# Moving the key-value products of a linear-attention block beside its output's products

**Trace summary.** One profiled execution on the slowest core, in us unless ns is written; L12 is line 12 of the kernel. 1 busy time (PEld: TensorE's weight loads), 2 busy tenths in 40 slices (PEclk: granted clock), 3 DMA queues, 4 the chain that ended last, 5 costly groups with the idle time before them and its releaser, 6 DMA issues.

```text
span 906.7 us, 20378 instructions
## 1 busy us (share of the span) xinstructions
PE 891.0 (98%) x8784; PEld 868.8 (96%) x8784; DVE 429.1 (47%) x637; ACT 319.8 (35%) x505; POOL 221.6 (24%) x167
## 2 busy tenths in 40 slices
PE   5899999999999999999999999999999999999998
PEld 4799999999999999999999999999999999999998
DVE  6985555555554555555436633333333333323332
ACT  3643233232333332333336633323333333333332
POOL 4783334333333333334325800000000000000000
PEclk9999999999999999999999999999999999999999
DMA  7622121221211121212412401101101100110000
GB/s 244 242 86 76 48 66 58 67 66 56 80 48 66 48 66 59 65 48 65 138 45 87 141 1 36 35 1 36 36 1 36 36 23 15 37 35 1 18 19 18
DMA packets 23994, 53.28 MB, mean 59 GB/s; under 512 B 2656, under 2 KB 3040, under 8 KB 23904
## 3 DMA queue, kind: packets, MB, share of 16 engines
q1 hardware_dynamic: 23904, 51.98, 17.5%
HBM read 42.53 MB, written 9.44 MB: 57 GB/s over the span
## 4 chain that ended last, share of the span: by engine, by line
PE 96%; DVE 2%; issue 1%; ACT 0%; DVEq 0%
PE hid L607 44%; PE acc L627 43%; PE att L679 4%; PE att L656 3%; PE att L666 1%; PE att L643 1%; DVE h_t L437 0%; DVE wi_lo L524 0%; PE acc L656 0%; DVE qk_in L456 0%; DVE hid L501 0%; DVE g_t L450 0%; DVE score L464 0%; PE acc L643 0%; ACT act_v L332 0%
## 5 line engine op out<-in xcount | busy, mean ns | idle before, releaser
L607 PE MATMUL hid<-x_hi,wi_hi 128*128 128x256 f32 x1152 | 325.2, 282 | 4.9 <-DVE wi_lo L524 3.5
L627 PE MATMUL acc<-g_hi,wo_hi 128*128 128x256 f32 x1152 | 319.7, 278 | 0.0
L607 PE MATMUL hid<-x_hi,wi_lo 128*128 128x256 f32 x1152 | 318.6, 277 | 0.0
L607 PE MATMUL hid<-x_lo,wi_hi 128*128 128x256 f32 x1152 | 318.5, 277 | 0.0
L627 PE MATMUL acc<-g_lo,wo_hi 128*128 128x256 f32 x1152 | 318.1, 276 | 0.0
L627 PE MATMUL acc<-g_hi,wo_lo 128*128 128x256 f32 x1152 | 318.0, 276 | 0.0
L607 PEld LDWEIGHTS hid<-x_hi,wi_hi 128*128 128x128 f32 x1152 | 216.2, 188 | 13.6 <-issue 9.8
L627 PEld LDWEIGHTS acc<-g_hi,wo_hi 128*128 128x128 f32 x1152 | 216.3, 188 | 0.2 <-DVE g_lo L518 0.2
L607 PEld LDWEIGHTS hid<-x_lo,wi_hi 128*128 128x128 f32 x1152 | 216.4, 188 | 0.0
L607 PEld LDWEIGHTS hid<-x_hi,wi_lo 128*128 128x128 f32 x1152 | 216.4, 188 | 0.0
L627 PEld LDWEIGHTS acc<-g_lo,wo_hi 128*128 128x128 f32 x1152 | 216.3, 188 | 0.0
(11 more groups left out here) (68 smaller groups left out, 469.4 us busy)
## 6 DMA issues: line engine op xcount, KB each, us to landing
raw<-w_dram SPq DMA_DIRECT2D x32, 384.0 KB, 4.5
a_in<-alpha_dram SPq DMA_DIRECT2D x24, 258.5 KB, 3.0
qk_in<-k_dram SPq DMA_DIRECT2D x24, 256.0 KB, 2.6
qk_in<-q_dram SPq DMA_DIRECT2D x24, 256.0 KB, 2.7
v_in<-v_dram SPq DMA_DIRECT2D x24, 256.0 KB, 2.9
x_scratch<-o_sb SPq DMA_DIRECT2D x12, 384.0 KB, 3.6
qk_in<-x_scratch SPq DMA_DIRECT2D x12, 384.0 KB, 3.3
out_dram<-o_sb SPq DMA_DIRECT2D x11, 384.0 KB, 2.6
```

The source lines that it names most:

```text
L607: last = nc.tensor.matmul(hid[:, G % 2, sub * PT:(sub + 1) * PT], wt[:, f, s * P:(s + 1) * P], x[:, part % 2, f, :], start=(f == 0 and n = ...
L627: last = nc.tensor.matmul(acc[:, o, 0:PT], wt[:, 2 * j + sub, o * P:(o + 1) * P], g[:, G % GB, sub * PT:(sub + 1) * PT], start=(j == 0 and ...
```

**Starting point.**

| | before |
|---|---|
| time, median of 3 runs | 908.3 us (908.1 to 908.41) |
| profiled execution, its own time | 908.5 us |
| its span | 906.7 us |
| PE (TensorE matmul) busy | 891.0 us, 98% |
| PEld (weight loads, overlapping) busy | 868.8 us, 96% |
| DVE (VectorE) busy | 429.1 us, 47% |
| ACT (ScalarE) busy | 319.8 us, 35% |
| POOL (GpSimd) busy | 221.6 us, 24% |
| chain that ended last, share of the span | PE 96%, DVE 2%, issue 1% |
| granted TensorE clock | 1.0 in all slices (2.4 GHz) |

**Task.**

```python
def _attn_ref(q, k, v, alpha) -> np.ndarray:       # 4 batches, 8 heads, 768 steps, 48 wide
    B, H, S, D = q.shape
    state = np.zeros((B, H, D, D), dtype=np.float32)
    y = np.zeros_like(q)
    for t in range(S):
        state = alpha[:, :, t, :, None] * state + np.einsum('bhd,bhe->bhde', k[:, :, t], v[:, :, t])
        y[:, :, t] = np.einsum('bhd,bhde->bhe', q[:, :, t], state)
    return y.astype(np.float32)

# reference(): x = attention output as (3072 tokens, 384)
#   x = g(x @ w_in) @ w_out,  g(h) = h for h >= 1, 0 for h <= -1, (h + 1)**2 / 4 between; w_in 384 x 2048
#   x = leaky_relu(x @ w_in2, 0.01) @ w_out2
```

**Change tried.** In steps G % 4 = 2 TensorE no longer does `kv(n)`; in steps G % 4 = 3 it does `kv(n)` and then `mix(n)`. VectorE's state sums `add_step(n)` move from step 2 to step 3, ahead of the low half of x. The work and its operands are the same.

```diff
--- before.py
+++ after.py
@@ -559,12 +559,12 @@
                     if n + 1 < BLOCKS:
                         scan_g(n + 1)
                 if G % 4 == 2:
-                    if n < LAST:
-                        add_step(n)
                     gate_step(G)
                     if n + 1 < BLOCKS:
                         kh_step(n + 1)
                 if G % 4 == 3:
+                    if n < LAST:
+                        add_step(n)
                     if n < BLOCKS:
                         x_step(n)
                     gate_step(G)
@@ -715,9 +715,9 @@
                 if n < BLOCKS:
                     if G % 4 == 1:
                         scores(n)
-                    if G % 4 == 2 and n < LAST:
-                        kv(n)
                     if G % 4 == 3:
+                        if n < LAST:
+                            kv(n)
                         mix(n)
                 up(G)
                 if G % 4 == 0 and n < LAST:
```

**Forecast.** TensorE was taken to bound the kernel. Per block, 0.33 us of entry and exit less 0.10 us for the seam leaves about 0.23 us; 18 times is 4.1 us off 908.3 us, giving 904.2 us, range 902.4 to 906.8.

**After the run.** New time over old: 0.9929, so faster.

The kernel with the change takes 902.23 us (median of 6 runs, 900.21 to 902.89), the kernel before 908.36 us (6 runs, 908.1 to 908.52). The ratio is 0.9929, 95% interval 0.9916 to 0.9942: 6.1 us or 0.7% faster. The forecast was 904.2 us with a range from 902.4 us.

A forecast was written before the change was run, and what follows sets the result against it.

The forecast's parts named there:

- TensorE is the bound, and only its stream counts: Whole kernel: chain that ended last is 96% TensorE, without waits where the change acts; only shortening TensorE's stream pays.
- The cost of a visit: Key-value products between feed-forward products: 0.83 us, of which 0.50 us their own and 0.33 us getting in and out.
- The seam: Between key-value products and the output's products: an added cost estimated at 0.10 us, the entry's excess over the beat.
- the 5.9 us named as the most: Whole kernel: the largest total saving, reached if joining key-value products to the output's products costs nothing.
- 18 equal blocks: Blocks 2 to 19: each saves about 0.23 us, 4.1 us in all.
- Nothing else on the path: VectorE's state sums, about 0.9 us ahead of x's remainder, fit its 1.67 us idle; transpose and v transfers stay unaffected.
- The way to the other side: Output's short weight loads exposed behind key-value products: 0.45 us where they join, 910.5 us in all; slower given 0.03.

**Why the prediction was right in kind and short in size.**

**The main cause.** The change took 6.1 us off 908.4 us because TensorE, which bounds the kernel, leaves and re-enters its stream of 128\*128 feed-forward products once less per block, and because the seam that replaces this is free: key-value products and the first of the output's products use weights of the same shape, 128\*64. A steady block went from 20.96 to 20.59 us with the same work. With a seam between unlike shapes (key-value products behind the output's products, whose last weights are 128\*32, or behind the scores, 64\*128) a block took 20.73 us both times, and the kernel 904.19 and 903.67 us, on a chip where the kernel before took 907.75 us. So of the 0.37 us saved, 0.14 us come from the matching shapes and 0.23 us from the visit that falls away. What a visit costs at its two ends is less settled: there both the shape and the type (fp32r to f32 and back) change, and no run parted them. The transposes, f32 products of the unchanged shape 128\*128, are entered without a loss, where the others cost 0.09 us, but the products behind them still lose 0.10 us, where the others lose 0.13 us.

**TensorE is the bound, and only its stream counts: right.** Its busy time fell by 6.0 us and the span by 6.3 us, with the same 20378 instructions; its waits, all at the start, were 13.0 us before and 12.8 us after.

**The cost of a visit: right.** The prediction split the 0.83 us of a visit of the key-value products into 0.50 us of their own and 0.33 us for getting in and out. After the change they hold the stream for 0.51 us, and the parts that fell away are 0.09 (the down products ahead), 0.10 (the end of the key-value products) and 0.13 us (the up products behind): 0.32 us.

**The seam: wrong, and this is the step that failed.** It was put at +0.10 us from the row of an entry, where 128\*128 turns into 128\*64. But the shape does not change at this seam. Key-value products in front of any other shape held the stream for 0.61 us; in front of the output's 128\*64 products they held it for 0.51 us. Beyond that, the output's products took 1.77 instead of 1.82 us, because they too no longer come behind another shape. So the seam came out at about 0.01 - 0.05 = -0.04 us, and the saving at 0.37 us a block, not 0.23 us; even the 5.9 us named as the most was too low. For an unlike seam the estimate fits, as the two kernels with one saved 20.96 - 20.73 = 0.23 us a block: the mistake was in not comparing the two forms, which both stood in the trace. The page TensorEngine Tiling (Array Packing) of the Trainium skill states under Key Properties: "Mode switching requires drain: Changing tiling mode (not just tile) drains the TensorE". The traces agree: the weight loads pause for 0.17 us between 128\*64 and 128\*32 and not at all at the new seam, and putting the narrow products first, which adds two changes a block, made it 20.87 us.

**From the block to the whole: 18 equal blocks, not quite.** Blocks 2 and 3 have no decayed state, so their output's products begin with 128\*32 weights and the new seam is an unlike one. The kernel after shows both kinds of seam, for block 3 and for block 4:

```profile
54.98 0.69 PE L666 MATMUL att<-v_in,k_n 128*64 128x64 f32 x16
55.59 1.08 PE L679 MATMUL att<-score,v_in 128*32 128x128 f32 x32
...
74.91 0.69 PE L666 MATMUL att<-v_in,k_n 128*64 128x64 f32 x16
75.42 0.96 PE L679 MATMUL att<-qk_in,decayed 128*64 128x128 f32 x16
```

The key-value products hold the stream for 0.61 us in front of 128\*32 and for 0.51 us in front of 128\*64. So 16 blocks at 0.37 us and two at 0.23 us are due, 6.4 us, and the profiled spans differ by 6.3 us. Blocks 5 to 19 gave 5.5 us of it, and 0.76 us had been gained by the start of block 4's output products (76.18 us before, 75.42 us after), where 2 x 0.23 + 0.32 = 0.78 us would be due. That this early part fits so well is in part luck. Only 0.22 us had been gained by block 3's output products (55.81 us before, 55.59 us after), over a stretch with waits and a changing clock, and another 0.22 us came because behind them the kernel before ran three groups at a slower pace (2.23, 2.12 and 2.12 us against 2.17, 2.04 and 2.04 us).

**Nothing else on the path: right.** The state sums, now ahead of the low half of x, end before the high half is there; VectorE still idles 1.28 us behind them. With the key-value products and the sums in the fourth step but apart from the output's products the kernel took 909.16 us, against 907.75 us before on the same chip: the later step is worth nothing by itself.

**The way to the other side** (a seam of 0.45 us, because short weight loads could not hide behind short products) did not occur. The unlike seams left 0.23 us of the 0.33 us, so in the prediction's terms the dearest seam measured was 0.10 us.

**What to carry to other kernels.**

Where TensorE is the bound and small products are slipped into a stream of large ones, count the visits and the changes of weight shape, not only the products: here joining two visits saved 0.23 us with a change of shape at the seam and 0.37 us without one, for a group of products that needs 0.5 us itself. Put small groups side by side so that the shape at each seam stays the same (128\*64 beside 128\*64, then 128\*32), and read both forms at a seam before pricing it.

**What the runs showed of the hardware beyond this.**

- Not all of an exit is the array's shape. The transposes have 128\*128 weights like the feed-forward products and start on the beat (209.89 to 210.01 us before), but the first product behind them is slow all the same, 0.20 us to the next one (210.37 to 210.57), and the down products behind them take 2.23 instead of 2.04 us: 0.09 us of this is the entry into the scores at their end, as in other groups ahead of the scores (2.13 us), and 0.10 us the exit. These are f32 products followed by fp32r ones; what part of the exit belongs to the type was not tried.

```profile
209.89 0.28 PE L607 MATMUL hid<-x_hi,wi_lo 128*128 128x256 f32 x1
210.01 0.60 PE L643 MATMUL att<-ident,qk_in 128*128 128x128 f32 x4
210.37 0.37 PE L627 MATMUL acc<-g_hi,wo_hi 128*128 128x256 f32 x1
210.57 0.28 PE L627 MATMUL acc<-g_lo,wo_hi 128*128 128x256 f32 x1
```

- Feed-forward products run at two paces at a granted clock of 1.0: mostly 0.113 us apart, but 0.118 us behind a visit, for some products or for much longer. With the key-value products alone in the fourth step the up products between the output's products and them stay at 0.118 us. This group has an exit in front and an entry behind and takes 2.32 us, where the other groups would make it 2.17 + 0.09 = 2.26 us; this accounts for the 0.05 us by which the block is longer than before. With the narrow products first, blocks 21 and 23 ran at the slower pace almost throughout (2.12 instead of 2.04 us a group, 20.40 instead of 19.81 us from one block's output products to the next's). What sets the pace is open.
- At the start the granted clock in the profiled run after falls to 0.50, which is 1.2 GHz, in the slice from 30 to 32 us, behind a wait of TensorE of 3.21 us that ended at 29.17 us; before, where the wait was 2.59 us and ended at 29.83 us, it stayed at 1.00.

```profile
26.00:28.00 2.00, 0.00 (x0) 0.00 (x0) 1.97 (x3) 2.00 (x3) 2.00 (x2) 1.00 0.51 203
28.00:30.00 2.00, 0.83 (x6) 0.86 (x7) 2.00 (x3) 0.14 (x1) 2.00 (x2) 0.93 0.00 2
30.00:32.00 2.00, 2.00 (x11) 2.00 (x11) 1.97 (x4) 0.42 (x1) 0.71 (x1) 0.50 0.90 314
```

  The columns are busy us of PE, PEld, DVE, ACT and POOL, then the granted clock, the DMA share and GB/s. The first 75 us also differ between kernels whose blocks 0 to 4 are nearly alike (block 4's output products start between 74.67 and 76.18 us), and the kernel before itself ranged over 2.7 us on the second chip. This clock does not mark the longer runs: of those 20 runs the three with a mean granted clock of 1.000 took 908.19 to 908.46 us, and the seventeen with 0.998 took 905.89 to 908.6 us. What makes the spread is open.
